# Products with V of two attention steps in one run, with four slots of transposed probabilities

## The diff under test

TensorE runs `values` only in odd steps, and then for two steps in a row, n - 4 and n - 3; VectorE writes the outputs of two steps, n - 5 and n - 4, in even steps, at their end (in the step of a mean-square product after the first `minima`). PT has four slots in place of three. The scratch SQ of the mean squares lies in ST, a buffer of weights, so the load of weight unit 2 waits for the end of the norm; the events of the mean squares move by some steps.

```diff
--- before.py
+++ after.py
@@ -37,9 +37,9 @@
 T_LAG, V_LAG, O_LAG = 2, 3, 4
 ALL = B * STEPS
 
-SQ_AT = (7, 16, STEPS + 1, STEPS + 6)
-ADD_AT = (None, 17, STEPS + 2, STEPS + 7)
-MS_AT, LOG_AT, EXP_AT, NEWTON_AT = STEPS + 9, STEPS + 11, STEPS + 11, (STEPS + 12, STEPS + 16, STEPS + 16)
+SQ_AT = (16, 17, STEPS + 2, STEPS + 7)
+ADD_AT = (None, STEPS + 1, STEPS + 6, STEPS + 8)
+MS_AT, LOG_AT, EXP_AT, NEWTON_AT = STEPS + 10, STEPS + 12, STEPS + 12, (STEPS + 16, STEPS + 16, STEPS + 17)
 
 def q_block(u):
 
@@ -152,7 +152,7 @@
         XC = sb("XC", [P, 2, 7, 2, CH], F32R)
         ST = sb("ST", [P, 2, 7, 2 * P], F32)
         WU0 = sb("WU0", [P, 2, 7, 2 * P], F32R)
-        SQ = sb("SQ", [P, 2, 2, CH], F32)
+        SQ = ST[:, 0, 0:6].rearrange("p a f -> p (a f)").rearrange("p (c s f) -> p c s f", c=2, s=2)
         onesm = sb("onesm", [P, P], F32)
         att = ExitStack()
         sb, pb = holder(att)
@@ -164,7 +164,7 @@
         KD = sb("KD", [P, 2, 2, S], F32R)
         Vt = sb("Vt", [P, 2, QB, 2 * D], F32)
         PR = sb("PR", [P, 3, 2, PAD + S], F32)
-        PT = sb("PT", [P, 3, 2, QB * P], F32)
+        PT = sb("PT", [P, 4, 2, QB * P], F32)
         NM = sb("NM", [P, 4, 2], F32)
         RS = sb("RS", [P, 4, 2, 2], F32)
         RE = sb("RE", [P, 4, 2], F32)
@@ -283,6 +283,7 @@
                 row = mlp * M1 + (u - UP[mlp]) % UNITS[mlp]
                 if u == 2:
                     sp.wait_ge(wu0_lo, 3)
+                    sp.wait_ge(xn_done, 2 * KT)
                 elif u > 2:
                     sp.wait_ge(wu_lo, 3 * (u - 2))
                 for at, half in ((1, 0), (5, 1)):
@@ -547,10 +548,10 @@
                     if g % 2 == 0:
                         w = z if len(ks) == 1 else len(ks) * P
                         act.wait_ge(t_done, b * NG + g + 1)
-                        wait(act, pv_done, b * STEPS + n - 2)
+                        wait(act, pv_done, b * STEPS + n - 3)
                         if ks[0] == 0:
-                            wait(act, o_evac, b * STEPS + n - 2)
-                        act.activation(PT[:, (b * STEPS + n) % 3, hh, ks[0] * P:ks[0] * P + w], TP[:, 0, 0:w],
+                            wait(act, o_evac, b * STEPS + n - 3)
+                        act.activation(PT[:, (b * STEPS + n) % 4, hh, ks[0] * P:ks[0] * P + w], TP[:, 0, 0:w],
                                        ACT.Copy).then_inc(evac_act, 1)
 
             def pad(b, n):
@@ -563,6 +564,8 @@
             def square(c, t):
 
                 act.wait_ge(o_evac, c * (STEPS + QB * t + 2) + (1 - c) * (QB * t + 4))
+                if c == 0 and t == 0:
+                    act.wait_ge(wu0_lo, 3)
                 if t >= 2:
                     act.wait_ge(sq_sum, c * (KT - 1) + t - 1)
                 act.nop(nofuse=True)
@@ -797,10 +800,10 @@
                     if g % 2:
                         w = z if len(ks) == 1 else len(ks) * P
                         dve.wait_ge(t_done, b * NG + g + 1)
-                        wait(dve, pv_done, b * STEPS + n - 2)
+                        wait(dve, pv_done, b * STEPS + n - 3)
                         if ks[0] == 0:
-                            wait(dve, o_evac, b * STEPS + n - 2)
-                        dve.tensor_copy(PT[:, (b * STEPS + n) % 3, hh, ks[0] * P:ks[0] * P + w], TP[:, 1, 0:w]
+                            wait(dve, o_evac, b * STEPS + n - 3)
+                        dve.tensor_copy(PT[:, (b * STEPS + n) % 4, hh, ks[0] * P:ks[0] * P + w], TP[:, 1, 0:w]
                                         ).then_inc(evac_dve, 1)
 
             def output(b, n):
@@ -812,7 +815,7 @@
                 for hh in range(2):
                     rows = slice(hh * D, (hh + 1) * D)
                     last = dve.tensor_tensor(X[rows, p, bass.ds((b + turn) * S + q0, z)], OP[rows, n % 2, 0:z],
-                                             PT[0:D, step % 3, hh, 0:z], ALU.mult)
+                                             PT[0:D, step % 4, hh, 0:z], ALU.mult)
                 last.then_inc(o_evac, 1)
 
             def add_square(c, t):
@@ -837,18 +840,22 @@
 
             def batch(b, first=False, last=False):
                 for n in range(STEPS):
-                    p, u = n // QB, n % QB
+                    early = root_events((MS_AT,), b, n)
                     for hh in range(2):
                         minima(b, n, hh)
                         if hh == 0 and (n >= 1 or not first):
                             recip(b, n - 1)
+                        if hh == 0 and early:
+                            output(b, n - O_LAG - 1)
+                            output(b, n - O_LAG)
                         if n >= T_LAG or not first:
                             evacuate(b, n - T_LAG, hh)
                         if hh == 0:
                             for c, _ in root_events((MS_AT + 1,), b, n):
                                 read_mean(c)
-                    if n >= O_LAG or not first:
-                        output(b, n - O_LAG)
+                    for m in (n - O_LAG - 1, n - O_LAG):
+                        if n % 2 == 0 and not early and (m >= 0 or not first):
+                            output(b, m)
                     for c, t in root_events(ADD_AT, b, n):
                         add_square(c, t)
                     for c, i in root_events(NEWTON_AT, b, n):
@@ -866,6 +873,7 @@
             for b in range(B):
                 batch(b, first=(b == 0), last=(b == B - 1))
             recip(B, -1)
+            output(B, -O_LAG - 1)
             for n in range(O_LAG):
                 output(B, n - O_LAG)
                 if n < T_LAG:
@@ -1064,7 +1072,7 @@
                     for hh in range(2):
                         last = pe.matmul(OP[hh * D:(hh + 1) * D, n % 2, 0:z],
                                   Vt[:, p % 2, j, hh * D:(hh + 1) * D],
-                                  PT[:, (b * STEPS + n) % 3, hh, j * P:j * P + z], start=(j == 0), stop=(j == nb - 1))
+                                  PT[:, (b * STEPS + n) % 4, hh, j * P:j * P + z], start=(j == 0), stop=(j == nb - 1))
                 last.then_inc(pv_done, 1)
 
             def mean_square(c):
@@ -1081,8 +1089,9 @@
                         transposes(b, n - T_LAG, 1)
                     for c, _ in root_events((MS_AT + 1,), b, n):
                         pe.wait_ge(ms_read, c + 1)
-                    if n >= V_LAG or not first:
-                        values(b, n - V_LAG)
+                    for m in (n - V_LAG - 1, n - V_LAG):
+                        if n % 2 and (m >= 0 or not first):
+                            values(b, m)
                     for c, _ in root_events((MS_AT,), b, n):
                         pe.wait_ge(onesm_set, 2)
                         pe.wait_ge(o_evac, b * STEPS + n - V_LAG)
```

## The program it belongs to

```python
def _attn_ref(q, k, v, s):                       # q, k, v: (4, 8, 576, 64), s: (4, 8, 576)
    scores = scale * np.matmul(q, k.transpose(0, 1, 3, 2))
    cum = np.cumsum(np.maximum(s, 0.0), axis=-1)
    bias = -(cum[:, :, :, None] - cum[:, :, None, :])
    scores = np.where(causal, -1000000000.0, scores + np.minimum(bias, 0.0))
    scores = scores - np.max(scores, axis=-1, keepdims=True)
    attn = np.exp(scores)
    attn = attn / (np.sum(attn, axis=-1, keepdims=True) + 1e-09)
    return np.matmul(attn, v)

def _moe_ref(x, w_gate, w_val, w_out, rms_g):    # x: (2304, 512)
    xn = x / np.sqrt(np.mean(x * x, axis=-1, keepdims=True) + 1e-06) * rms_g
    g = xn @ w_gate
    return g * (1.0 / (1.0 + np.exp(-g))) * (xn @ w_val) @ w_out

def _moe2_ref(x, w_in, w_out):
    h = x @ w_in
    return (h - np.tanh(h)) @ w_out
```

## Baseline

| | before |
|---|---|
| time, median of 3 runs | 1020.01 us (1019.08 to 1021.74) |
| the profiled execution's own time | 1021.2 us |
| span of the profiled execution | 1019.4 us |
| granted TensorE clock | 1.0 throughout |
| last product with V of the attention | about 231 us from the start of the span |
| busy in the span: PE, PEld, DVE, ACT, POOL | 97%, 89%, 75%, 53%, 56% |

### Its profile

One profiled execution on the slowest core, in us unless ns is written; L12 is line 12 of the kernel. 1 busy time (PEld: TensorE's weight loads), 2 busy tenths in 40 slices (PEclk: granted clock), 3 DMA queues, 4 the chain that ended last, 5 costly groups with the idle time before them and its releaser, 6 DMA issues.

```text
span 1019.4 us, 18062 instructions
## 1 busy us (share of the span) xinstructions
PE 991.9 (97%) x6084; PEld 910.5 (89%) x6084; DVE 762.2 (75%) x1535; ACT 543.5 (53%) x1159; POOL 575.0 (56%) x560
## 2 busy tenths in 40 slices
PE   5999999999999999999999999999999999999998
PEld 4777677779999999999999999999889998899887
DVE  6888989877798768787677767797756867478543
ACT  5777777765543455544544445555445545355432
POOL 7976887965886029781068840499005970079200
PEclk9999999999999999999999999999999999999999
DMA  8344444312222211222212221122214222131122
GB/s 276 104 132 138 131 141 142 95 34 64 81 63 84 62 63 62 83 73 63 73 62 63 84 73 52 63 84 73 65 50 145 64 82 63 62 124 63 52 62 94
DMA packets 48267, 87.75 MB, mean 86 GB/s; under 512 B 5074, under 2 KB 14290, under 8 KB 48178
## 3 DMA queue, kind: packets, MB, share of 16 engines
q1 hardware_dynamic: 48178, 86.60, 27.3%
HBM read 77.28 MB, written 4.87 MB: 81 GB/s over the span
## 4 chain that ended last, share of the span: by engine, by line
PE 92%; DVE 4%; issue 2%; ACT 1%; DMA 1%; DVEq 0%
PE BK L1096 26%; PE BK L1097 26%; PE BK L1098 26%; PE OP L1065 5%; PE TP L1049 5%; PE SC L1034 3%; DVE PR L781 2%; PE SC L1035 2%; ACT PR L540 1%; DVE X L814 1%; DVE PT L803 0%; DMA KD<-X 0%; ACT PR L560 0%; PE BK L1152 0%; DMA X<-in_s 0%
## 5 line engine op out<-in xcount | busy, mean ns | idle before, releaser
L1096 PE MATMUL BK<-XC,WU 128*128 128x384 f32 x840 | 281.8, 335 | 0.1
L1098 PE MATMUL BK<-XC,WU 128*128 128x384 f32 x840 | 280.7, 334 | 0.0
L1097 PE MATMUL BK<-XC,WU 128*128 128x384 f32 x840 | 280.7, 334 | 0.0
L405 POOL TENSOR_TENSOR ST<-ST 128x256 f32<-128x256 f32 x60 | 58.5, 975 | 297.8 <-DMA ST<-in_w_up 297.5
L880 DVE TENSOR_TENSOR WU<-ST,WU 128x512 fp32r<-128x512 f32 x177 | 182.6, 1036 | 0.0
L1096 PEld LDWEIGHTS BK<-XC,WU 128*128 128x128 f32 x840 | 157.7, 188 | 1.3 <-issue 0.8
L1097 PEld LDWEIGHTS BK<-XC,WU 128*128 128x128 f32 x840 | 157.7, 188 | 0.3
L1098 PEld LDWEIGHTS BK<-XC,WU 128*128 128x128 f32 x840 | 157.7, 188 | 0.0
L677 ACT ACTIVATE WD<-WR 128x512 fp32r<-128x512 f32 x84 | 53.1, 632 | 168.5 <-PE BK L1098 168.5
L928 DVE TENSOR_TENSOR WD<-WR,WD 128x512 fp32r<-128x512 f32 x84 | 60.8, 724 | 105.0 <-ACT WD L677 105.0
L621 ACT ACTIVATE WU<-ST 128x512 fp32r<-128x512 f32 x177 | 116.8, 695 | 0.5 <-POOL ST L408 0.5
(11 more groups left out here) (111 smaller groups left out, 1964.8 us busy)
## 6 DMA issues: line engine op xcount, KB each, us to landing
ST<-in_w_up SPq DMA_DIRECT2D x120, 256.0 KB, 2.8
WR<-in_w_down SPq DMA_DIRECT2D x84, 256.0 KB, 2.6
Kraw<-in_kT SPq DMA_DIRECT2D x15, 576.0 KB, 4.2
Qraw<-in_qT SPq DMA_DIRECT2D x15, 576.0 KB, 6.1
out_rows<-HF SPq DMA_DIRECT2D x18, 256.0 KB, 2.1
QO<-QA SPq DMA_DIRECT2D x15, 288.0 KB, 6.5
Vt<-in_v SPq DMA_DIRECT2D x16, 256.0 KB, 2.9
Kraw<-in_kT SPq DMA_DIRECT2D x2, 288.0 KB, 3.4
```

The source lines that it names most:

```text
L405: pool.tensor_tensor(raw[:, 3], raw[:, 6], raw[:, 5], ALU.add).then_inc(s_done, 1)
L1096: pe.matmul(dst, w(0), x(0), start=start, stop=False, skip_group_check=skip_group_check)
L1097: pe.matmul(dst, w(0), x(1), start=False, stop=False, skip_group_check=skip_group_check)
L1098: return pe.matmul(dst, w(1), x(0), start=False, stop=stop, skip_group_check=skip_group_check)
```

## Measured

The kernel now needs 1.2% more time.

The kernel became slower: 1033.46 us, median of 4 runs (1029.09 to 1034.73), against 1020.86 us for the kernel before on the same chip (4 runs, 1019.08 to 1021.74); the ratio is 1.0116 with a 95% interval of 1.0102 to 1.0131. The prediction was 1010.5 us, with a range from 1003 to 1020 us. The execution with the profile is the fastest of the four (1029.09 us, granted clock 1.0); the other three had a mean granted clock of 0.993 and took 1032.2 to 1034.7 us.

A forecast was written before the change was run, and what follows sets the result against it. The prediction took TensorE to set the attention's pace, with VectorE close behind. Fewer edges (-13.6 us) plus unevenness (+4 us) came to about -9.5 us, so 1010.5 us, with a range from 1003 to 1020 us.

The forecast's parts named there:

- side change: Moved mean-square events and later weight load, outside the pairing: put at about nothing.
- The gain at the edges of the runs: TensorE in attention: fewer edges between products with V and scores save 13.6 us, on the path.
- 40 pairs of gaps: TensorE: 40 runs of products in place of 80 remove 40 x 0.34 = 13.6 us.
- unevenness: Attention, even against odd steps: about 0.1 us more waiting per pair of steps, 4 us in all.
- the bare even steps: TensorE's even steps have no products, so transposes come sooner behind scores; these waits already cost 8.8 us.
- the two outputs: VectorE gets two outputs of 0.58 us in every even step; part of the added unevenness.
- the strongest way to the slower side: Even steps wait 0.5 us each for reciprocal or TP: 20 us against 13.6, 1026 us; slower had chance 0.17.
- the waits of the odd steps: TensorE's waits for reciprocals and TP's emptying; in odd steps the long run of products hides them.
- VectorE's load need not bind: VectorE, busy 51.4 of 60 us in the attention, needn't bind, as its floor lies at about 180 us.
- A floor of 180 us: VectorE's load lets the 210 us of attention shrink to about 180 us at the very best.

## Looking back

### Why the prediction was wrong

**The cause.** Work was put into lumps between two engines that are both near full and may be only one step apart. With the pairing alone undone and every side change kept, the kernel took 1018.59 us, against 1033.46 us with it: by the ratios to the kernel before, 1.0116 and 0.9989, the pairing costs 13.0 us. The pairing has two halves. TensorE's long run of products, 2.2 us at the most, leaves VectorE without scores: it waited for them up to 1.9 us at a time, before at most 1.2 us. That this half costs is shown: with the next scores moved ahead of the run the kernel took 5.8 us less. VectorE's two outputs in a row, 1.2 us, delay the next minima, and TensorE's next scores, transposes and PSUM banks hang on these. This half is read from the timelines (TensorE waited 0.55 us behind such a pair, and up to 1.40 us in the kernel with the moved scores); no run shows it by itself. In the steps between the long runs TensorE has no products to fill its waits with, and this part too is not shown by itself.

**The gain at the edges of the runs: right in kind, too large.** The prediction put the gaps of 0.17 us at the edges of the runs at 40 x 0.34 = 13.6 us. In 185 us of attention the gaps ahead of the products fell from 8.9 us to 4.2 us, and those ahead of the scores from 52 to 33, which at 0.17 us each is 3.2 us: 7.9 us in these 185 us, or about 9 us over the 210 us of the attention. The step that failed here is the count, 40 pairs of gaps: not every one of the 80 runs had shown a gap. The trace before has 54 and 52 of them, 18.0 us together, and half of that is 9.0 us. The Trainium skill ("TensorEngine Tiling (Array Packing)", section "Key Properties") says that changing the tiling mode drains TensorE; the trace agrees, with 0.17 us of standing weight loads between the 128x64 products and the 128x128 work on either side, and fewer of them after the change.

**That unevenness would cost only 4 us: this step failed.** The prediction knew both halves, the bare even steps and the two outputs, and priced them at 0.1 us per pair of steps. In the same 185 us, the waits ahead of the transposes rose from 20.5 to 33.9 us, by 13.4 us, and the waits ahead of the scores by 9.2 - 33 x 0.17 = 3.6 us, 17 us in place of the 4 us of the sum, over some 35 pairs, 0.5 us each. Against 7.9 us of fewer gaps this makes 9 us, and the last run of products ended 8.4 us later. From the first products with V to the last run the attention took 7.0 us longer; the other 1.4 us of the 8.4 stood already at the first products, behind a load. So the waits and gaps account for the loss to within 2 us. The prediction named 0.5 us for each pair, 1026 us, as the strongest way to the slower side, and that is the size that was measured; it gave a slower kernel a chance of 0.17. It held that the long run would hide the waits of the odd steps, so that they would balance those of the even ones. What it hid was TensorE's waits, while VectorE, busy 51.4 of 60 us, lost time that it had little slack to make up.

**That VectorE's load need not bind, as its floor was far: wrong reading of the load.** A floor of 180 us for the 210 us of attention holds only if VectorE always has work at hand. It had waited 17.6 us in 185 us for scores already, on a TensorE that was busy 93% of the time: the two engines paced each other in turns. In 72 us of each trace (150 to 222 us before, 154 to 226 us after) VectorE was busy 61.1 us and 59.5 us, so it stood for 10.9 us and 12.5 us. Its longest stands there were 0.9 us before; after, four were 1.3 to 1.9 us long, and each of these began in a long run of products.

**That the wait named in the profile is the wait that costs: not so.** The transposes' wait for the padding, 16.9 us in 185 us after the change, looked like the loss. With the padding written from a constant, a step earlier, it was gone, yet the paired kernel took 1034.25 us and the unpaired one 1020.18 us, 14.1 us apart, and the time stood under other names ahead of the same transposes and of the scores, in part as waits for the emptying of TP and for the minima. The named wait was where TensorE happened to meet the others first.

**How much each half costs.** With the scores of the next step moved ahead of the long run, so that VectorE has work in it, the kernel took 1026.67 us, 5.8 us less. With the products cut to the last block of keys in both kernels, so that no run is long, pairing still cost 8.0 us (1015.00 against 1007.27 us). With outputs of 8 columns, two in 0.70 us in place of 1.21, it cost 8.8 us (1031.84 against 1023.62 us). Each half taken down thus leaves some 7 to 9 us of the 13, and none leaves nothing. But the 13.0 us hold what went with the lower clock of most executions of the changed kernel, and the kernels with small outputs ran at full clock. At full clock, from the first products to the last run, the pairing cost 9.3 us with full outputs and 8.3 us with small ones, so that shorter outputs are worth 1.0 us in that comparison. A kernel with both halves taken down at once wasn't tried, nor one with the outputs alone in pairs, so that nothing else has a share is not shown. With single outputs in the odd steps, the kernel took 1039.28 us, as the second half of the long run then waited for its PSUM bank, 17.6 us in 185; this tells nothing on the outputs by themselves, only that the two banks for the products are tight as well. ScalarE is drawn in too: it may write a slot of PT only when the output that reads it is done, and it waited 5.7 us in 185 us for outputs after the change, 21 times, before 0.2 us once. What that wait costs by itself wasn't tried.

**The clock.** The profiled execution of the changed kernel had a granted clock of 1.0 and took 1029.09 us; the three others, at 0.993, took 1032.2 to 1034.7 us. So some 8 us of the loss are the order of work and 3 to 6 us went with the lower clock, which the prediction hadn't thought of. What lowered it in those three isn't shown, as only the execution at 1.0 has a profile. The kernel before ran at 0.997 to 1.0 and the unpaired one at 0.998 to 1.0.

**The side changes.** That they come to about nothing was right: 0.9989, with an interval of 0.9980 to 0.9998.

### What to carry to other kernels

When two engines feed each other through buffers that hold one step, don't gather the work of one into every second step to save its edges, unless the other has a backlog to live on meanwhile: here, in 185 us, gaps worth 7.9 us were saved and some 17 us of waits came back. Before such a change, look for waits in both directions (VectorE for TensorE's scores, and TensorE for VectorE's minima and emptied banks); if both are there, the engines pace each other by turns, and the sum of edges saved need be no gain. Count the gaps that the trace shows, and not the edges that the program has. A named wait is priced by taking it away, not by its length: taking away the 16.9 us one here won nothing.

### What the runs showed of the hardware

The granted clock of TensorE fell in stretches in which TensorE had stood for part of the time, even in kernels that are busy nearly all the time. The clearest case is the kernel with single outputs, in which the long run waited 2.34 us for a PSUM bank. Its timeline of TensorE, and its busy times in two stretches of 1 us (PEclk is the column behind POOL's):

```profile
117.57 2.40 PE L1074 MATMUL OP<-PT,Vt 128*64 128x128 f32 x20 [2.34 <-DVE X L817]
119.90 0.74 PE L1043 MATMUL SC<-KA,QA 128*128 128x448 f32 x1
```

```profile
118.00:119.00 1.00, 1.00 (x14) 1.00 (x12) 0.65 (x4) 0.92 (x3) 0.27 (x1) 0.50 0.00 0
121.00:122.00 1.00, 1.00 (x9) 0.91 (x8) 0.78 (x4) 0.53 (x2) 1.00 (x2) 1.00 0.16 41
```

From 115 to 120 us TensorE was busy 2.66 of 5 us. The run began at 117.57 us, the granted clock was 0.50 from 118 to 120 us and 1.00 again from 121 us on. The 20 instructions took 2.40 us in place of 1.31, and a 128x448 product of the scores took 0.74 us in place of 0.47. The Trainium skill ("TensorE: Matmul & The Clock Gate", "Part 1: The HAM clock gate") gives the clock two levels, 1.2 and 2.4 GHz; the trace agrees, with stretches at 0.50 and at 1.00 of full speed. In the kernel with pairs whose padding was written from a constant, the stands were shorter: TensorE stood for 1.02 us and 0.48 us between 90 and 93 us, and the clock was 0.50 from 93 to 99 us. It doesn't fall each time: in the changed kernel's profiled execution TensorE was busy 3.01 of 5 us from 90 to 95 us, and the clock stayed at 1.00. Over a whole execution the lower clock is little (0.993), but the 3 to 6 us that went with it were a quarter to two fifths of the measured loss in the slower executions of the changed kernel.

Two outputs of 8 columns took 0.70 us and two of 128 columns 1.21 us on VectorE: most of such an instruction with few columns is a fixed cost, about 0.17 us for each of the four.
